# Phase factors moved from the middle transform into the matrices of stages one and three, with more buffers for x and the spectrum

### What does this kernel compute?

```python
def _attn_ref(x, h):                       # x: 4 x 5696 x 128, h: 5696 x 128
    B, S, D = x.shape
    L = 2 * S
    Xf = np.fft.rfft(x, n=L, axis=1)
    Hf = np.fft.rfft(h, n=L, axis=0)
    return np.fft.irfft(Xf * Hf[None], n=L, axis=1)[:, :S, :]

y = _attn_ref(x, h).reshape(B * S, D)
y = _moe_ref(x=y, ...)                     # 8 experts, capacity N // 8, 128 -> 1024 -> 128
return _moe2_ref(x=y, ...)                 # 8 experts, top one, 128 -> 1024 -> 128
```

### Which lines change?

The phase factor of residue n2 and frequency k is a factor of each entry of the result of stage one. It moves out of the 90 matrices of stage two into the matrix of stage one, which becomes one matrix per residue, and for the way back into the matrix of stage three.

- `dft_fwd1` grows from 96 x 2 x 90 to 96 x 64 x 2 x 90 numbers, and each group's load gets a fifth transfer of 96 x 720 numbers (270 KB). `dft_inv1` likewise: each group of stage three gets a third transfer of 96 x 712 numbers (267 KB), and its matmuls wait for it too. `dft_mid` shrinks from 90 tiles of 192 KB to one, loaded after the second group of x.
- `xin` and `fwd1` have XB = 4 buffers, `aout` AB = 3. Two of the four memsets of the unused rows of `xin` are DVE's, two POOL's.
- In stage two the load of step k + 6 waits for the forward matmul of step k (`s2_x`) and stands ahead of the store of step k - 3.
- The loops of stages one and two are written out; that of stage three stays.
- The buffers of stages one and two are tensors of their own, given back ahead of `arena`. Small tables that are filled early stand in front of them.

```diff
+XB, AB = 4, 3
...
-            def load_x(g, u, i):
-                if not isinstance(i, int):
-                    sp.wait_ge(s1_h, G * (g - 1))
+            def load_x(g):
+                u = g % XB
+                if g >= XB:
+                    sp.wait_ge(s1_h, G * (g - XB + 1))
                 for a, b in split(N1):
...
+                sp.dma_start(fwd1[u][0:KP, :, :, :], fwd1_d[:, G * g:G * (g + 1), :, :]).then_inc(x_ld[u], 16)
+            for g in range(NG):
+                if g < XB:
+                    sp.wait_ge(s_xpad[g], 1)
+                load_x(g)
+                if g == 1:
+                    sp.dma_start(mid[:, :], mid_d[:, :]).then_inc(s_mid, 16)
...
-            def stage2(i):
-                for u in range(NB2):
-                    k = NB2 * i + u
-                    if not isinstance(i, int):
-                        sp.wait_ge(s2_z, k - NB2 + 1)
-                    sp.dma_start(a_in[u][:, :], avk[bass.ds(k, 1)].rearrange("k p s -> (k p) s")).then_inc(a_ld[u], 16)
-                    sp.dma_start(m_in[u][:, :], mid_d[bass.ds(k, 1)].rearrange("k p s -> (k p) s")).then_inc(a_ld[u], 16)
-                    if u == NB2 - 1 or not isinstance(i, int):
-                        store_z(k - (NB2 - 1), u + 1)
+            for k in range(K1):
+                if k + NB2 < K1:
+                    sp.wait_ge(s2_x, k + 1)
+                    sp.dma_start(a_in[k % NB2][:, :], avk[k + NB2:k + NB2 + 1].rearrange("k p s -> (k p) s")).then_inc(a_ld[k % NB2], 16)
+                if k >= 3:
+                    store_z(k - 3)
...
-            sp.dma_start(inv1[0:KP, :, :], inv1_d[:, :, :]).then_inc(s_i1, 16)
...
+                sp.dma_start(inv1[u][0:KP, :, :, :], inv1_d[:, bass.ds(g * G, G), :, :]).then_inc(z_ld[u], 16)
...
+                if m == 0:
+                    pe.wait_ge(x_ld[u], 80 * (g // XB + 1))
...
-                    pe.wait_ge(a_ld[u], 32 * (i + 1))
+                pe.wait_ge(a_ld[u], 16 * (k // NB2 + 1))
...
-                    pe.wait_ge(z_ld[u], 32 * (i + 1))
+                    pe.wait_ge(z_ld[u], 48 * (i + 1))
...
-                    if not isinstance(i, int):
-                        act.wait_ge(a_st[u], 32 * i)
+                if m == 0 and g >= AB:
+                    act.wait_ge(a_st[g % AB], 32 * (g // AB))
```

More of the change, by code:

```diff
@@ L241, in build, with cv @@
         bank = [ctx.enter_context(nc.psum_tensor(f"bank{i}", [P, 512], F32)) for i in range(8)]
+        tabs = sb("tabs", [P, TABW])
+        wg1 = sb("wg1", [P, E])
+        idg = sb("idg", [P, D + E])
+        tri = sb("tri", [P, P], BF16)
+        ones = sb("ones", [P, P], BF16)
+        ones_r = sb("ones_r", [P, P], F32R)
+        imsh = sb("imsh", [P, P], BF16)
+        sh = sb("sh", [P, P], BF16)
+        dsb = sb("dsb", [P, NC + 1], BF16)
+        with ExitStack() as conv:
+            def cv(name, *dims):
+                return conv.enter_context(nc.sbuf_tensor(name, [P, *dims], F32))
+            xin = [cv(f"xin{i}", B + 1, G * D) for i in range(XB)]
+            fwd1 = [cv(f"fwd1{i}", G, 2, K1) for i in range(XB)]
+            aout = [cv(f"aout{i}", 2, G, SEQH) for i in range(AB)]
+            mid = cv("mid", MID)
+            a_in = [cv(f"a_in{i}", SEQH) for i in range(NB2)]
+            hsp = [cv(f"hsp{i}", 2, D) for i in range(2)]
+            xri = [cv(f"xri{i}", SEQ) for i in range(2)]
+            prod = [cv(f"prod{i}", 2, SEQ) for i in range(2)]
+            zout = [cv(f"zout{i}", SEQ) for i in range(2)]
         arena = sb("arena", [P, ARENA])
@@ L255, in carve @@
                                **{k: d for k, d in zip(names, dims)})
[L257 to L271, removed]
+        inv1 = [carve(G, 2, N1) for _ in range(2)]
         zin = [carve(2, G, SEQ) for _ in range(2)]
-        assert at[0] <= stage1_end
         yout = [carve(B, G * D) for _ in range(2)]
@@ L388, in build @@
         s1_dve = sem("s1_dve")
-        a_st = [sem(f"a_st{i}") for i in range(2)]
+        a_st = [sem(f"a_st{i}") for i in range(AB)]
         a_ld = [sem(f"a_ld{i}") for i in range(NB2)]
@@ L518, in stage1 @@
[L518 to L529, removed]
@@ L734, in rows_T @@
+            pe.wait_ge(s_mid, 16)
+            pe.wait_ge(s1_act, R2)
+            pe.wait_ge(s1_dve, R2)
+            for k in range(K1):
+                stage2(k)
+            inverse2(K1 - 2)
+            inverse2(K1 - 1)
             def rows_T(t, u, m):
@@ L1026, in _, with store_a @@
             yv = y_d.rearrange("(b n m) d -> n b (m d)", b=B, m=R2)
[L1028 removed]
+            def store_a(g):
+                u = g % AB
                 act.wait_ge(s1_dve, G * (g + 1))
@@ L1076, in _ @@
-            stage2(0)
-            with act.Fori(1, K1 // NB2) as i:
-                stage2(i)
+            for t in range(R2):
+                g, m, q = t // G, t % G, t % 2
+                if m == 0 and g >= AB:
+                    act.wait_ge(a_st[g % AB], 32 * (g // AB))
+                act.wait_ge(s1_re, t + 1)
+                copy(aout[g % AB][0:K1, 0, m, 0:SEQ], bank[q][0:K1, :])
+                act.wait_ge(s1_h, t + 1)
+                copy(aout[g % AB][0:K1, :, m, SEQ:SEQH],
+                     bank[4 + q][0:K1, 0:2 * D].rearrange("p (r d) -> p r d", r=2)).then_inc(s1_act, 1)
+                if m == G - 1:
+                    store_a(g)
```

262 lines of the change are left out of this document (109 added, 153 removed).

### What did one profiled run look like?

One profiled execution on the slowest core, in us unless ns is written; L12 is line 12 of the kernel. 1 busy time (PEld: TensorE's weight loads), 2 busy tenths in 40 slices (PEclk: granted clock), 3 DMA queues, 4 the chain that ended last, 5 costly groups with the idle time before them and its releaser, 6 DMA issues.

```text
span 2290.9 us, 34896 instructions
## 1 busy us (share of the span) xinstructions
PE 1936.3 (85%) x10057; PEld 1490.5 (65%) x10057; DVE 1268.5 (55%) x4025; ACT 949.8 (41%) x2046; POOL 716.5 (31%) x618
## 2 busy tenths in 40 slices
PE   7786898699913889787879797978779999999998
PEld 3343444355511667666666666766579999999998
DVE  2223777522376676666666666411346666666665
ACT  2333787522121333333333333433335555555554
POOL 0001000000043435353535454545414344444434
PEclk9998999899955899998999999988989999999999
DMA  6876999777685011111110101101178888888885
GB/s 185 256 239 219 306 309 312 243 193 203 182 312 187 23 36 30 40 30 41 29 43 27 45 27 45 47 29 35 40 264 280 282 278 283 280 281 283 278 283 171
DMA packets 161012, 382.26 MB, mean 167 GB/s; under 512 B 29813, under 2 KB 88876, under 8 KB 135581
## 3 DMA queue, kind: packets, MB, share of 16 engines
q1 hardware_dynamic: 120749, 287.59, 39.5%
q10 hardware_dynamic: 11696, 57.94, 7.3%
q0 software_dynamic: 28480, 35.66, 5.4%
HBM read 273.07 MB, written 109.13 MB: 167 GB/s over the span
## 4 chain that ended last, share of the span: by engine, by line
PE 56%; issue 15%; POOL 9%; DMA 9%; DVE 7%; SPq 2%; ACT 1%; another core or an unknown queue 1%; ACTq 0%; POOLq 0%; DVEq 0%
PE bank L951 8%; PE bank L952 8%; PE bank L953 8%; POOL sorted L1659 5%; PE bank L864 5%; DMA arena<-in_dft_mid_dram 4%; POOL xr L1650 4%; PE bank L767 3%; PE bank L768 2%; DMA arena<-in_h_dram 2%; PE bank L688 2%; PE bank L689 2%; PE bank L788 2%; DVE ge L1395 2%; PE bank L887 2%
## 5 line engine op out<-in xcount | busy, mean ns | idle before, releaser
L1154 ACT ACTIVATE arena<-bank 128x356 f32<-128x356 f32 x512 | 238.9, 469 | 525.1 <-PE bank L887 413.4
L1553 DVE SCALAR_TENSOR_TENSOR hlo<-bank,hhi 128x374 fp32r<-128x374 f32 x544 | 297.8, 548 | 191.3 <-ACT hhi L1187 137.1
L864 PE MATMUL bank<-arena 128*128 128x356 f32 x1024 | 402.5, 476 | 0.0
L1187 ACT ACTIVATE hhi<-bank 128x374 fp32r<-128x374 f32 x544 | 262.9, 483 | 251.4 <-PE bank L953 209.5
L1687 POOL DMA_INDIRECT out_dram<-orow,slot x204 | 247.0, 1211 | 381.4 <-DVE slot L1592 323.7
L1650 POOL DMA_INDIRECT xr<-conv_y,idx x192 | 211.3, 1101 | 202.1 <-PE bank L828 133.8
L885 PE MATMUL bank<-xhi,wsp 128*128 128x356 f32 x512 | 258.1, 504 | 12.4 <-issue 5.2
L1659 POOL DMA_INDIRECT sorted<-arena,slot x192 | 194.2, 1011 | 143.9 <-DVE slot L1332 82.4
L951 PE MATMUL bank<-xhi,wsp 128*128 128x374 f32 x544 | 193.2, 355 | 3.0 <-DMA wsp<-w_split 3.0
L864 PEld LDWEIGHTS bank<-arena 128*128 128x128 f32 x1024 | 186.3, 195 | 0.7
L1631 POOL TENSOR_TENSOR wsp<-arena,wsp 128x1024 fp32r<-128x1024 f32 x16 | 40.8, 2551 | 464.2 <-ACT wsp L1104 464.2
(11 more groups left out here) (216 smaller groups left out, 3693.8 us busy)
## 6 DMA issues: line engine op xcount, KB each, us to landing
wsp<-w_split SPq DMA_DIRECT2D x136, 1024.0 KB, 5.4
arena<-spec_a SPq DMA_DIRECT2D x90, 320.0 KB, 3.4
spec_a<-arena ACTq DMA_DIRECT2D x16, 1600.0 KB
spec_b<-arena SPq DMA_DIRECT2D x90, 256.0 KB, 3.5
arena<-spec_b SPq DMA_DIRECT2D x16, 1280.0 KB
arena<-in_dft_mid_dram SPq DMA_DIRECT2D x90, 192.0 KB, 4.3
arena<-in_moe_w_dram SPq DMA_DIRECT2D x32, 512.0 KB, 6.3
w_split<-wsp ACTq DMA_DIRECT2D x16, 1024.0 KB, 5.7
```

The source lines that it names most:

```text
L864: r = mm(bank[Z1[t % 2]][:, 0:T1], w2raw[u][:, f * D:(f + 1) * D], h32[:, f, :], start=(f == 0), stop=(f == FC - 1))
L1154: nc.scalar.activation(h32[:, f, :], bank[H1[q % len(H1)]][:, 0:T1], ACT.Relu).then_inc(m_hh[0], 1)
L1187: nc.scalar.activation(hh[:, f, 0:T], bank[f % 4][:, 0:T], ACT.Relu).then_inc(m_hh[m_], 1)
L1553: v.scalar_tensor_tensor(hl[:, f, 0:T], bank[f % 4][:, 0:T], 0.0, hh.bitcast(F32)[:, f, 0:T], ALU.max, ALU.subtract).then_inc(m_hl[m_], 1)
```

### What were the times without the change?

| | before |
|---|---|
| median of three runs | 2297.41 us |
| lowest and highest | 2294.53, 2301.22 us |
| the profiled execution | 2292.75 us |
| its span, first to last instruction | 2290.9 us |
| PE, DVE, ACT, POOL busy | 85%, 55%, 41%, 31% |
| moved by DMA | 382.26 MB |

### What did the forecast say?

Waits for loads, more lead time than bandwidth, were taken to bound stages one and two; -35.3 - 31.7 - 0.4 + 0.9 = -66.5 us gave 2226.3 us from the profiled run, 2230.9 from the median; forecast 2229, range 2215 to 2253 us.

### Did it help?

Run time went down by 1.5%.

| | before | after |
|---|---|---|
| median | 2298.94 us (4 runs) | 2266.71 us (4 runs) |
| the profiled execution | 2292.75 us | 2268.49 us |
| its span | 2290.9 us | 2266.7 us |
| moved by DMA | 382.26 MB | 373.62 MB |

The ratio of the times is 0.9847, with an interval of 0.9808 to 0.9886: 1.5% faster where the forecast of 2229 us stood for 3%. One of the four runs of after took 2383.34 us at a mean granted clock of 0.88 against 0.93 and is not in the ratio; the other three have a median of 2264.93 us.

The account below looks back on a forecast made before the run.

Parts of the forecast that it names:

- the working: Stage one, DMA's floor: 146.1 us of engine time plus 14.9 us for added bytes, 161.0 us, reaching 165.5 us.
- a floor of 151.8: Stage one, PE's end: start at 12 us, 2.2 us for a slow first step, 137.6 us for 64 steps.
- The second rival: Stage one set by DMA, through uneven engines or SP's issues: 182 us, whole kernel 2243 us; chance 0.20.
- uneven engines: Stage one: transfers of 10 and 9 rows always load the same engines, about 7% more, DMA's floor near 177 us.
- What is late next?: Stage two, waits removed: PE 2.16 us a step, ACT 2.02, DVE 1.99, DMA 1.77; 31.7 us gained.
- at most a step of lead is lost out of six: Stage two: loads still wait by the store in SP's list; called small and counted with the first rival.
- The first rival: Stage two: ACT and DVE waiting for each other make the step 2.30 us; 12.5 us less gained, 2241 us; chance 0.13.
- The cover of 2.5 us: Stage three: spec_b's queue nearly done at 8.4 us, PE needs it at 11.2; hides an addition of 1.0 to 1.4 us.
- The third rival: Stage three loses its cover: the added transfer lands 1 us late per group, 14 us lost, 2243 us; chance 0.10.
- That rival's worst case: Stage three: PE's clock falls after long enough waits, 2 us more each time, at worst 2271 us.
- Instruction loads: Written-out stages one and two: instructions for 154 steps loaded over full DMA engines; 2310 us at 40 loads; slower, chance 0.03.
- both stages at their upper bounds: Stages one and two: the range's lower end of 2215 us, taken as -73.4 us from the profiled time.

Follow-up runs that it names:

- e6: The kernel before with three zout buffers instead of two, nothing else: 2284.75 us, ratio 0.9984, stage two 238.7 us.
- after_again: The changed kernel unaltered, run once more as base line in a later comparison: 2269.0 us, ratio 0.9843 to the kernel before.
- e1: The changed kernel with three zout buffers instead of two: stage two 207.3 us against 231.2, profiled run 2268.33 us.
- e2: The changed kernel with the store of step k - 3 issued ahead of the load of step k + 6 in stage two: 2231.0 us, ratio 0.9735.
- e3: The changed kernel with four inv1 buffers instead of two, each matrix loaded ahead on its own semaphore: 2255.47 us, ratio 0.9794, stage three 185.3 us.
- e7: The changed kernel with each group's stage three matrix loaded a second time into an unread buffer: 2378.35 us (one run), stage three 313.3 us.
- e10: The changed kernel with the fwd1 loads of stage one issued by POOL instead of SP: 2276.08 us (one run), stage one 172.4 us.
- e8: The changed kernel with the fwd1 load cut to 16 rows (5.8 KB) from the fifth group on: 2247.3 us (one run), stage one 170.7 us.

### Why was the prediction wrong, point by point?

**What bounded the kernel before** was read rightly. The waits of the earlier trace rows are gone, and e6 shows that the load's lead, and not `zout`, held stage two.

**Stage one: right in kind, 6 us short.** The DMA queues took 50.8% + 43.4% of 169.6 us, 159.8 us of all sixteen engines; the working had 161.0. The tail is 10.6 us (PE's last matmul ends at 163.5 us, the store lands at 174.1) where 10.9 was taken. Missed is PE's end: 163.5 us for a floor of 151.8, above which 5.3 us had been allowed for. These are the rows, PE in stage one of after:

```profile
PE bank L681 <- DMA fwd<-in_dft_fwd_dram: 15.1, 2, 12.2
PE bank L681 <- ACT aout L1034: 3.8, 5, 1.2
```

Of the 11.7 us, 2.9 are one wait for a load in mid-stage, and 1.8 more are two slower steps behind it (3.43 and 2.64 us), where the clock fell (100 to 104 us, above). Five waits for ACT are 3.8 us. The first steps at the low clock cost 3.1 us instead of the 2.2 of the sum, and the rest lies in small gaps. ACT is late because its own stores' issues hold it: the chain of waits lists issues of 3.15, 2.74, 2.56 and 2.53 us. The prediction had priced SP's issues at up to 2.08 us and passed over ACT's, which stand in front of copies; and it expected a granted clock near 1 throughout. In after_again PE waits for a load only at the start, and the stage ends at 167.7 us, the forecast itself. So 168 us was within the spread, at its favourable end. The second rival (182 us) fell as a time. SP's five issues do take 7.0 to 11.9 us a group from 51.3 to 108.9 us, where SP has hardly a pause, but four groups of buffers cover all of it but the one wait of 2.9 us. By uneven engines the floor would have been 177 us, and the same code ended stage one at 167.7 to 176.7 us; no run shows which engines ended last.

**Stage two: the step that failed.** "What is late next?" was answered by going through PE, ACT, DVE and the DMA share. Each of these was right: 2.16 us a step for PE (e1), room for ACT and DVE, a share of 0.79 against 0.75. Missing was a loop of two buffers around a latency. A buffer's round is copy, issue, landing; with two buffers the step can't be below half of it, (0.59 + 4.2 + 0.1) / 2 = 2.45 us, for 89 steps 25.8 us above PE's 2.16. Measured as missing: 25.1 us. The landing of the kernel before was in its profile, 3.5 us for these stores in its list of transfers (shown above), and would have given (0.6 + 3.5 + 0.1) / 2 = 2.1 us, just under 2.16: already a warning. The other half was in the diff. In the kernel before SP issues a store about 1.1 us or more behind the load of the matrices (303.86 and 304.95 us, for one) and just ahead of the next load; the change puts the 320 KB load 0.6 to 0.8 us *ahead* of the store, and the added 0.7 us of landing decide. The prediction looked at this order only for what it does to the load's lead ("at most a step of lead is lost out of six"), and not for what the load does to the store. The first rival came nearest in time (2.30 us a step) but by another cause, ACT and DVE waiting for one another; e1 and e2 rule that out.

**Stage three: right mechanism named as a rival, cover mis-sized.** The start, from SP's first load of `spec_b` to the first matmul, takes 12.2 us instead of 10.5, 1.7 us more, for which the sum had 1.3. Two more matmuls of 1.71 us instead of 0.86 at the low clock follow, 1.7 us. With the 5.6 us of the later waits (20.5 - 14.9) that is 9.0 of the 10.2 us. The cover of 2.5 us was taken to hold an addition of 1.0 to 1.4 us, the time of 0.27 MB alone at 190 to 285 GB/s. But a transfer at the end of a queue isn't priced by its bytes: it was at hand 10.1 us after its issue, 12.0 us after the group's first one, where the last packets of `spec_b` before had been through at 8.4 us. The addition is thus 3.6 us, not 1.0 to 1.4, and PE waits 0.6 to 0.9 us in every second group, seven times. The third rival had 1 us in each of 14 groups. e3 shows that the cover was lost by the order on the queue: 8.1 us come back with the same bytes. That rival's worst case, 2271 us with the clock falling for 2 us each time, was too mild: from the matmul at 460.31 us to the stage's end e7 takes 253.3 us, where after takes 134.9 us from the same group on (463.84 us).

**Instruction loads** cost nothing that can be seen: the list that had 43 before has 52 in after, and none stands among PE's waits of stages one and two.

**The range.** By the prediction's own terms both stages at their upper bounds give 72.7 us, not 73.4; nothing rests on the difference. What decided was not the spread of the terms but the term that wasn't there, the store's round in stage two, with 25.1 of the 42.3 us.

### What carries over to other kernels?

When a wait is taken away, list for what is late next not only the engines' and the queues' busy time but also every ring of buffers: (work + issue + landing) divided by the number of buffers is a floor for the step, whatever the shares say. Then read the order of issues on each queue: what a store or a small late load stands behind sets its landing more than its own size does, and moving the store ahead of the load (e2) was worth as much as a buffer. Load what doesn't depend on the last stage well ahead, since a microsecond's wait in a dense stretch of matmuls can cost far more than a microsecond.

### What did the hardware show unasked?

- TensorE's clock can stay at 0.50 for 250 us while PE is busy all the time, after a wait of 1.48 us (e7), and for the last 40 us of the stage after one of 0.96 us (e1). Stage three then runs at about half its pace. Other waits of such lengths had no effect (1.51 us in e7), or one of a few us (1.96 us in stage one of e10).
- A store of 256 KB lands in 2.2 us ahead of a load of 320 KB and in 4.2 us behind it, on one queue, at nearly the same DMA share (e2 and after).
- In the crowded part of stage one of after an issue on SP mostly takes 1.1 to 3.9 us, and two in a row on ACT take 2.1 to 4.0 us; it is 2.2 us even for 5.8 KB (e8). What sets their length stays open.
- Stage one of the same code took between 167.7 and 176.7 us in eight profiles. A single profile can't judge a change of a few microseconds there.
